# Head 2's preparation moved behind the third score tile, and a head's one-hot rows spread by two transfers

### What does this kernel compute?

```python
def _attn_ref(q, k, v, centroids):
    ...
    q_assign = np.argmax(np.einsum('bhsd,hcd->bhsc', q_n, c_n), axis=-1)
    k_assign = np.argmax(np.einsum('bhsd,hcd->bhsc', k_n, c_n), axis=-1)
    mask = q_assign[:, :, :, None] == k_assign[:, :, None, :]
    scores = scale * np.matmul(q, k.transpose(0, 1, 3, 2))
    scores = np.where(mask, scores, -1000000000.0)
    scores = scores - np.max(scores, axis=-1, keepdims=True)
    attn = np.exp(scores)
    attn = attn / (np.sum(attn, axis=-1, keepdims=True) + 1e-09)
    return np.matmul(attn, v).astype(np.float32)
# then, on x [1536, 512]:
#   g = P(h) / Q(h), h = x @ w_in (2048 wide); x = g @ w_out
#   g = h - tanh(h), h = x @ w_in;             out = g @ w_out
```

### What does the change do?

- `spread_hot` sends the one-hot rows of a head with two transfers (one for the queries' half, one for the keys' half) where it had six (one for each tile). POOL writes the table with the cluster as the outer and the tile as the inner index, so that the source's 96 partitions are in the destination's order.
- Head 2's units X0 and X1, and their copies and splits, come after the third score tile (tile 2, in step 0) and no longer ahead of the main loop. On ACT the two copies stand behind the exponential of tile 1, on DVE the two splits are in step 1.
- Head 1's HOT and head 2's SIM are in step 2 (they were in step 1); head 2's HOT is last in step 5 (it was ahead of the values); the steps that read the similarities and finish the table of head 2 go with them.
- The first score tile waits for head 0's one-hot rows ahead of its second product only, and the keys' first half is transposed into bank `pv` and no longer into a bank of the scores.

```diff
--- before.py
+++ after.py
@@ -275,8 +275,9 @@
         first = [(g, u) for g, u, _ in FIRST_UNITS[:-1]]
         early_at = {k: [] for k in range(TILES)}
         late_at = {k: [] for k in range(TILES)}
-        late_at[1] = [(1, HOT), (2, SIM)]
-        early_at[3], early_at[4], early_at[5] = [(3, X0)], [(3, X1)], [(2, HOT)]
+        late_at[2] = [(1, HOT), (2, SIM)]
+        early_at[3], early_at[4] = [(3, X0)], [(3, X1)]
+        late_at[5] = [(2, HOT)]
         for g in range(3, HEADS):
             if g > 3:
                 early_at[T * g - 17].append((g, X0))
@@ -284,10 +285,10 @@
             early_at[T * g - 12].append((g, SIM))
             late_at[T * g - 9].append((g, HOT))
         SIM_FIRST_AT = {T * g - 13: g for g in range(3, HEADS)}
-        READ_AT = {1: 2} | {T * g - 12: g for g in range(3, HEADS)}
+        READ_AT = {2: 2} | {T * g - 12: g for g in range(3, HEADS)}
         TOP_AT = READ_AT
-        TOP2_AT = {0: 1, 3: 2} | {T * g - 10: g for g in range(3, HEADS)}
-        FINISH_AT = {0: 1, 4: 2} | {T * g - 10: g for g in range(3, HEADS)}
+        TOP2_AT = {0: 1, 4: 2} | {T * g - 10: g for g in range(3, HEADS)}
+        FINISH_AT = {0: 1, 5: 2} | {T * g - 10: g for g in range(3, HEADS)}
         RZ_AT = [2 * T * p + 14 for p in range(PAIRS - 2)] + [TILES - 2 * T, TILES - 2]
         after_rz = {p: 3 if p < PAIRS - 2 else 0 for p in range(PAIRS - 1)}
         ROWS_OUT_AT = {2 * T * p + 13 + (2 if n else 0): p for p, n in after_rz.items()}
@@ -336,7 +337,7 @@
 
         def hot_landed(g):
 
-            return 6 * 16 * (g // QK_BUFS + (g % QK_BUFS != 0))
+            return 2 * 16 * (g // QK_BUFS + (g % QK_BUFS != 0))
 
         hot0_sim, hot0 = (s_ps[0][:, 1, at:at + 2 * T * C].rearrange("p (t c) -> p t c", c=C) for at in (0, 2 * T * C))
         hot0_nat = [probs[i][:, :].rearrange("p (t x) -> p t x", x=P) for i in (1, 2)]
@@ -505,9 +506,9 @@
                 sp.wait_ge(prep_done, prepared(g, SIM))
                 sp.wait_ge(dup_in[g % QK_BUFS], spread_landed(g))
                 wait_copied(sp, g, HOT)
-                for c in range(T):
-                    sp.dma_start(qk_b[g % QK_BUFS][D:D + C, :, c * P:(c + 1) * P].bitcast(F32),
-                                 hot_t[c * C:(c + 1) * C, :, :].bitcast(F32)).then_inc(hot_in[g % QK_BUFS], 16)
+                for a in range(2):
+                    sp.dma_start(qk_b[g % QK_BUFS][D:D + C, a, :].bitcast(F32).rearrange("c (t x) -> c t x", x=P),
+                                 hot_t[0:T * C, a, :].bitcast(F32)).then_inc(hot_in[g % QK_BUFS], 16)
 
             def rows_out(p):
 
@@ -670,7 +671,7 @@
                 pool.wait_ge(top2_done, g)
                 if g > 1:
                     pool.wait_ge(prep_done, prepared(g - 1, HOT))
-                link(pool.tensor_tensor(hot_nat[:, :, :].rearrange("p a (t c) -> p t a c", c=C),
+                link(pool.tensor_tensor(hot_nat[:, :, :].rearrange("p a (c t) -> p t a c", c=C),
                                         hot[:, :, :].rearrange("p (t a) c -> p t a c", a=2),
                                         top2[:, :].rearrange("p (t a) -> p t a", a=2).unsqueeze(3).broadcast_to(
                                             [P, T, 2, C]), ALU.subtract))
@@ -899,8 +900,6 @@
                     act.activation(qk_b[0][D:D + C, 1, HALF:2 * HALF], BANK["pr"][D:D + C, 0:HALF], ACT.Copy,
                                    scale=-BIG).then_inc(hot0_k_late, 1)
             exp_tile(0)
-            copy_unit(2, X0)
-            copy_unit(2, X1)
 
             def g_high(n):
                 act.wait_ge(g_done, n + 1)
@@ -1025,6 +1024,9 @@
                         copy_unit(g, u)
                 for m in exps[-1:]:
                     exp_tile(m)
+                if k == 0:
+                    copy_unit(2, X0)
+                    copy_unit(2, X1)
                 for g, u in early_at[k]:
                     if u in (X0, X1) or (g, u) == (HEADS - 1, RZ):
                         copy_unit(g, u)
@@ -1200,7 +1202,7 @@
             def head_0_keys():
 
                 dve.wait_ge(hot0_t, 2)
-                dve.tensor_scalar(qk_b[0][D:D + C, 1, 0:HALF], BANK["s0a"][D:D + C, 0:HALF], -BIG, None,
+                dve.tensor_scalar(qk_b[0][D:D + C, 1, 0:HALF], BANK["pv"][D:D + C, 0:HALF], -BIG, None,
                                   ALU.mult).then_inc(hot0_k, 1)
 
             def row_max(m):
@@ -1242,8 +1244,6 @@
             read_sim(1)
             read_top(1)
             row_max(1)
-            qk_low(2, X0)
-            qk_low(2, X1)
 
 
             def split_weights(c):
@@ -1390,12 +1390,17 @@
                 if k in TOP2_AT and k >= T:
                     read_top2(TOP2_AT[k])
                 pt_low(k, 1)
-                if k in TOP2_AT and k < T:
+                if k in TOP2_AT and 0 < k < T:
                     read_top2(TOP2_AT[k])
                 if k % 12 == 11 and k < TILES - 2 or k == TILES - 3:
                     row_inverse(k // 12)
                 for m in SCORES_AT.get(k, ()):
                     row_max(m)
+                if k == 0:
+                    read_top2(TOP2_AT[0])
+                if k == 1:
+                    qk_low(2, X0)
+                    qk_low(2, X1)
                 if k in READ_AT:
                     read_sim(READ_AT[k])
                     read_top(READ_AT[k])
@@ -1522,7 +1527,7 @@
             def head_0_hot():
 
                 pe.wait_ge(hot0_zero, 2)
-                for a, half, bank in ((0, 0, "s1a"), (1, 0, "s0a"), (1, 1, "pr"), (0, 1, "s1b")):
+                for a, half, bank in ((0, 0, "s1a"), (1, 0, "pv"), (1, 1, "pr"), (0, 1, "s1b")):
                     pe.wait_ge(hot0_ready, a + 1)
                     for t in range(HT):
                         last = pe.transpose(BANK[bank][0:D + C, t * P:(t + 1) * P],
@@ -1536,9 +1541,6 @@
                     pe.wait_ge(dup_in[b], spread_landed(g))
                     if g == 0:
                         pe.wait_ge(hi0_copied, 2)
-                        pe.wait_ge(hot0_q, 1)
-                        pe.wait_ge(hot0_k, 1)
-                        pe.wait_ge(hot0_k_late, 1)
                     else:
                         pe.wait_ge(hot_in[b], hot_landed(g))
                 if m == 1:
@@ -1547,6 +1549,10 @@
                     pe.wait_ge(exp_done, m - 1)
                 cols = slice((m % T) * P, (m % T + 1) * P)
                 for part in range(2):
+                    if m == 0 and part == 1:
+                        pe.wait_ge(hot0_q, 1)
+                        pe.wait_ge(hot0_k, 1)
+                        pe.wait_ge(hot0_k_late, 1)
                     for half in range(2):
                         keys = slice(half * HALF, (half + 1) * HALF)
                         if part == 0:
@@ -1617,8 +1623,6 @@
             similarities(1, 0)
             unit(1, SIM)
             score_tile(1)
-            unit(2, X0)
-            unit(2, X1)
 
             def hidden(n):
                 j, f = divmod(n, NF)
@@ -1719,13 +1723,16 @@
                 later = SCORES_AT.get(k, ())
                 for m in later[:1]:
                     score_tile(m)
+                if k == 0:
+                    unit(2, X0)
+                    unit(2, X1)
                 for g, u in early_at[k]:
                     unit(g, u)
                 if k >= HT:
                     values(k)
                 for m in later[1:]:
                     score_tile(m)
-                if k == 1:
+                if k == 2:
                     similarities(2, 0)
                 for g, u in late_at[k]:
                     unit(g, u)
```

### What does the profiler show before the change?

How to read it: one execution, slowest core, us unless ns; L and a number is a source line. 1 busy time by engine, 2 the same in 40 slices (tenths; PEclk the granted TensorE clock), 3 DMA queues, 4 the chain that set the end, 5 groups by cost and what they waited for, 6 DMA issues and landing times.

```text
span 767.8 us, 12000 instructions
## 1 busy us (share of the span) xinstructions
PE 756.2 (98%) x4114; PEld 676.8 (88%) x4114; DVE 637.4 (83%) x942; ACT 542.2 (71%) x1060; POOL 339.4 (44%) x389
## 2 busy tenths in 40 slices
PE   8899999999999999999999999999999999999998
PEld 7899999999999888888888888887999899988996
DVE  5899898989997999999887799987888866677563
ACT  5788888989998888888766688666556435553442
POOL 3436556556666332222222224326465645454432
PEclk9999999999999999999999999999999999999999
DMA  7577577667441442000000000200121113311202
GB/s 177 100 182 166 137 204 162 141 173 161 99 121 32 147 136 68 1 0 1 1 0 1 1 27 29 82 1 28 65 101 55 55 56 122 126 55 55 83 29 82
DMA packets 68557, 62.71 MB, mean 82 GB/s; under 512 B 30704, under 2 KB 54800, under 8 KB 68496
## 3 DMA queue, kind: packets, MB, share of 16 engines
q1 hardware_dynamic: 68352, 61.91, 29.7%
q10 hardware_dynamic: 144, 0.03, 0.0%
HBM read 37.78 MB, written 3.19 MB: 53 GB/s over the span
## 4 chain that ended last, share of the span: by engine, by line
PE 91%; ACT 3%; DVE 3%; issue 2%; POOL 1%; POOLq 0%; DVEq 0%; ACTq 0%
PE y_ps L1654 16%; PE h_ps L1636 16%; PE h_ps L1688 15%; PE y_ps L1709 11%; PE s_ps L1556 8%; PE pt_ps L1567 7%; PE pv_ps L1590 7%; PE h_ps L1709 6%; PE pr_ps L1488 1%; PE pr_ps L1518 1%; ACT probs L824 1%; ACT pt_hi L831 1%; PE pr_ps L1487 1%; PE pt_ps L1599 1%; DVE pt_lo L1221 1%
## 5 line engine op out<-in xcount | busy, mean ns | idle before, releaser
L742 POOL TENSOR_TENSOR g_lo<-f_t,g_hi 128x512 fp32r<-128x512 f32 x48 | 62.6, 1305 | 184.5 <-ACT g_hi L909 184.5
L1221 DVE TENSOR_TENSOR pt_lo<-pt_ps,pt_hi 128x384 fp32r<-128x384 f32 x192 | 99.0, 551 | 20.5 <-ACT pt_hi L831 19.4
L831 ACT ACTIVATE pt_hi<-pt_ps 128x384 fp32r<-128x384 f32 x192 | 83.9, 491 | 24.9 <-PE pt_ps L1567 24.3
L774 POOL TENSOR_TENSOR g_lo<-h_sb,g_hi 128x384 fp32r<-128x384 f32 x64 | 79.2, 1263 | 50.2 <-ACT g_hi L1065 50.2
L1208 DVE TENSOR_REDUCE nmax<-s_ps 128x1 f32<-128x768 f32 x96 | 90.6, 944 | 2.2 <-PE s_ps L1556 2.1
L824 ACT ACTIVATE probs<-s_ps,nmax 128x768 f32<-128x768 f32 x96 | 87.0, 906 | 4.4 <-DVE nmax L1208 4.4
L1567 PE MATMUL pt_ps<-ident,probs 128*128 128x128 f32 x576 | 80.5, 275 | 2.2 <-DVE pt_lo L1221 1.4
L1654 PE MATMUL y_ps<-g_hi,w_hi 128*128 128x512 f32 x192 | 75.0, 391 | 0.6 <-POOL g_lo L742 0.6
L1654 PE MATMUL y_ps<-g_hi,w_lo 128*128 128x512 f32 x192 | 74.8, 390 | 0.0
L1654 PE MATMUL y_ps<-g_lo,w_hi 128*128 128x512 f32 x192 | 74.8, 389 | 0.0
L1636 PE MATMUL h_ps<-x_lo,w_hi 128*128 128x512 f32 x192 | 74.8, 389 | 0.0
(11 more groups left out here) (208 smaller groups left out, 2185.7 us busy)
## 6 DMA issues: line engine op xcount, KB each, us to landing
raw<-in_moe_w_in_dram SPq DMA_DIRECT2D x16, 512.0 KB, 4.7
wo_raw<-in_moe_w_out_dram SPq DMA_DIRECT2D x16, 512.0 KB, 3.6
ka<-qk_b SPq DMA_DIRECT2D x31, 192.0 KB, 3.7
w_raw<-in_moe_w_in_dram SPq DMA_DIRECT2D x16, 256.0 KB, 3.6
w_raw<-in_moe_w_out_dram SPq DMA_DIRECT2D x16, 256.0 KB, 4.4
raw_qk<-in_q_dram SPq DMA_DIRECT2D x16, 192.0 KB, 4.1
raw_qk<-in_k_dram SPq DMA_DIRECT2D x16, 192.0 KB, 4.5
qa<-qk_lo SPq DMA_DIRECT2D x16, 192.0 KB, 3.9
```

The lines of the kernel that those rows point to most:

```text
L774: pool.tensor_tensor(g2_lo[q % 2][:, gi, :], h_sb[gi][:, :], g2_hi[q % 2][:, gi, :].bitcast(F32), ALU.subtract).then_inc(g2_lo_done, 1)
L831: act.activation(pt_hi[k // HT % 2][:, HT * h:HT * h + HT, tq * P:(tq + 1) * P], pt_ps[h][:, 0:HALF].rearrange("p (c q) -> p c q", c=HT), ...
L1221: dve.tensor_tensor(pt_lo[k // HT % 2][at], pt_ps[h][:, 0:HALF].rearrange("p (c q) -> p c q", c=HT), pt_hi[k // HT % 2][at].bitcast(F32), ...
```

### How long did it take before?

| | before |
|---|---|
| time, median of 3 runs | 770.87 us (770.84 to 771.14) |
| time of the profiled execution | 769.66 us |
| its span in the profile | 767.8 us |
| PE busy | 756.2 us (98%) |
| DVE busy | 637.4 us (83%) |
| ACT busy | 542.2 us (71%) |
| POOL busy | 339.4 us (44%) |
| PE on the chain that ended last | 91% |
| granted PE clock | 9 (90% or more) in all 40 slices |

### What was predicted before the run?

The prediction took PE, 98% busy, as the bound, so only its idle time in the prologue could be saved. Terms of 0.7 + 0.3 = 1.0 us off 770.87 gave 769.9 us, range 768.9 to 771.1.

### Faster or slower?

Run time stayed within half a per cent, up by 0.28%.

The changed kernel is slower. Its median is 771.31 us over 22 runs (770.32 to 775.02); 22 runs of the kernel before have a median of 769.22 us (768.52 to 771.89), 1.65 us under the 770.87 us of the first three, which are among them and belong to their seven slowest (770.84 us and more). The ratio is 1.0028, with a 95% interval of 1.002 to 1.0036. In another set on one chip it was 1.0021 (1.0009 to 1.0033). The profiled executions differ by 1.30 us (769.66 and 770.96), their spans by 1.4 us.

A forecast was written before the change was run, and what follows sets the result against it.

The forecast's parts named there:

- head 2's HOT, last in step 5, no longer waits 0.47 us for a split: Last term, for head 2's HOT: its 0.47 us wait for a split goes, 0.2 to 0.4 us more saved.
- the first product fills a gap of 0.33 us: At the first scores, held 0.33 us by the one-hot rows' copy: the first product fills this, worth about 0.3 us.
- steps 0 to 2 come forward by about a microsecond: Head 2's transposes go into a 0.92 us gap; about a microsecond gained, most given back in step 2 awaiting splits.
- two issues save 2.6 us: Before head 1's first scores (0.93 us gap): two issues save 2.6 us, rows land near 28.6, scores 0.4 to 0.9 earlier.
- the way to slower: Two transfers queue behind head 2's four 192 KB transfers, land at 30.5 us; tile 6 a microsecond later, 771.9 us; slower 0.06.
- POOL's write in strides is off the path: POOL's table, now written in strides of six elements, was claimed to be off the path; no size given.

### Why was the prediction wrong?

I had forecast 769.9 us, 1.0 us faster than 770.87, and the kernel got 2.1 us slower (771.31 against 769.22). The main cause is one wait, and it is shown: head 3's similarities stood idle for 1.05 us, until 36.23 us, for ACT to empty the PSUM bank `pr_ps`, which head 2's HOT unit had filled just before. The change had moved that unit from ahead of the values of step 5 to the end of the step. Moving it back in the changed kernel brought 769.59 us, against 771.31; moving it alone in the kernel before brought the same wait (1.04 us) and 770.88 us, against 769.41.

The stated time looks better than the forecast was: it was taken off the median of the first three runs, which are 1.65 us above that of all 22. The time was missed by 1.4 us, the change in time by 3.1 us. The sum of the forecast was also 0.13% of the time and not, as it says, a little under 0.2%.

- **That head 2's HOT, last in step 5, no longer waits 0.47 us for a split, worth 0.2 to 0.4 us.** This is the step that failed. I looked at what the unit waited for in its old place, and not at who waits for it in the new one: the next unit on PE, head 3's similarities, writes the same bank. (The diff shows it in a line that the change leaves alone: `SIM_FIRST_AT` puts these similarities at the end of step 5, behind `late_at[5]`.) Of the new wait, 0.47 us is the copy out of the bank with its signals: that much stayed when ACT made the copy ahead of the exponential of tile 8. The other 0.58 us is that ACT made this exponential first. The gain was nothing even by itself. The old wait did go, but PE then waited 0.29 us for the exponential of tile 7 ahead of the scores of tile 9: from the scores of tile 8 to those of tile 9 it took 1.95 us where it had taken 2.06, and HOT's own 0.17 us had left that stretch. The wait for the bank turned a lead of 0.60 us at the scores of tile 9 into a loss of 1.04 us at step 6.
- **That the first product fills a gap of 0.33 us and steps 0 to 2 come forward by about a microsecond, most of it given back in step 2.** The first half is right: the gap is gone and step 1 began 1.10 us earlier. Little was given back in step 2: PE's weight load did wait 0.40 us there for head 2's splits, but step 3 still began 0.98 us earlier. The lead went later, at the scores of tile 6, which waited for the one-hot rows.
- **That two issues save 2.6 us and, issued from 25.3 to 26.6 us and landed near 28.6, bring tile 6 forward by 0.4 to 0.9 us.** Right in the main: issued from 25.47 to 26.77 us, landed at about 28.9 us, tile 6 0.50 us earlier (28.95 for 29.45). But the gain hangs less on issue time than I thought. I took 1.9 us to landing, a median over the whole attention. In this stretch the DMA engines are full (their share was 0.98 to 1.00 from 20 to 26 us), and the two transfers took 2.8 us. With two small transfers moved behind them they were issued 1.2 us earlier, took 3.9 us instead of 2.7, and tile 6 gained nothing (29.11 for 29.05 us): here the backlog of the rings ends the wait. In the kernel before, with only the two transfers changed, fewer issues did help: the last rows landed at about 28.3 us instead of 29.4, and tile 6 started 1.10 us earlier. About half of that was lost on the way to step 6, in part to a wait for the exponential of tile 6, which left 0.6 us in the span and nothing that the timed runs can tell (0.9999, interval 0.999 to 1.0007). The Trainium skill, "DMA: Bandwidth & Descriptors", section "Queues, rings and completion order", says that each DMA engine consumes the descriptors of a ring in ring order; the trace fits this, with 3.9 us for the earlier issue and 2.7 us for the later, and does not prove it.
- **As the way to slower, that the two transfers queue behind head 2's transfers and tile 6 comes a microsecond later, 771.9 us.** The queueing is there, and it did not make tile 6 later than before. The measured time came near this one by luck, for another reason.
- **That POOL's write in strides is off the path.** Right: it took 559 ns (median) where it took 512, and nothing waited for it.

Even without the move of HOT the forecast gain of 1.0 us is not there to see: the rest of the change took 769.59 us against 769.41 (ratio 1.0005, 0.9996 to 1.0014), though its span was 0.6 us shorter in the one trace.

What stays open. The profiled executions differ by 1.3 us and the medians of many runs by 2.1 us. Most of this difference lies in which executions were profiled: that of the kernel before (769.66 us) was 0.4 us slower than its median, that of the changed kernel (770.96 us) 0.35 us faster. Another 0.2 us of the spans comes near 258 us, where attention hands over to the first feed-forward layer; it was not followed further. And 8 of the 22 runs of the changed kernel had a mean granted clock of 0.995 to 0.999 and took 771.32 to 775.02 us; the median of the other 14 is 770.99 us. A mean clock of 0.998 or less stood beside 10 of the 34 timed runs of the changed kernel and 5 of the 56 of the kernel before whose clock is on record. Whether the change makes such runs more frequent was not tested; the counts leave it possible.

### What carries over to other kernels?

Before a unit is moved, list what it holds as well as what it waits for. For a PSUM bank that several units share, look up the next writer on PE and the place of the copy in ACT's program, and keep other PE work between the two that is longer than the copy and all that ACT does ahead of it. Such a neighbour can stand in a line that the diff leaves alone. And when a wait is for a transfer, see how full the DMA engines are in that stretch before counting saved issue time: of 2.5 us of earlier issue 1.1 us arrived in one run here, and of 1.2 us nothing in another. Last, take a forecast off the median of many runs: three runs were 1.65 us off here, more than the change that was forecast.

### What was not expected of the hardware?

One profile caught a dip of PE's clock. It is of the run with the coefficient transfers moved, at the start of the second feed-forward layer; columns: PE, PEld, DVE, ACT, POOL busy, granted clock, DMA share, GB/s:

```profile
522.00:524.00 2.00, 1.48 (x9) 1.16 (x7) 2.00 (x3) 1.23 (x4) 2.00 (x3) 1.00 0.00 0
524.00:526.00 2.00, 1.31 (x6) 0.99 (x6) 2.00 (x3) 1.57 (x5) 2.00 (x2) 1.00 0.00 0
526.00:528.00 2.00, 1.50 (x5) 1.50 (x6) 0.45 (x1) 1.13 (x3) 1.95 (x3) 0.66 0.00 0
528.00:530.00 2.00, 2.00 (x8) 2.00 (x7) 0.56 (x1) 1.06 (x1) 0.73 (x1) 0.50 0.00 0
530.00:532.00 2.00, 2.00 (x12) 2.00 (x12) 1.50 (x3) 0.96 (x2) 0.00 (x0) 0.98 0.00 0
```

PE had been idle for 0.58 and 1.13 us shortly before, and the clock fell to 0.50 (1.2 GHz of 2.4): products of 128x384 took 520 ns instead of 340. The start of the later tanh tiles went from 0.2 us ahead of the kernel before to 1.4 us behind it, so the dip cost 1.6 us. The mean granted clock of this execution was 0.998. The same two gaps (0.6 and 1.1 us) are in all eight traces, and in the other seven the clock stayed at 1.00 there. So what made it fall is not shown; what is shown is that the same kernel can lose 1.6 us in one execution and not in another, and that differences of 1 us have to be read from several traces and not from one time.
